# Three-stage kernel on one core: when the early table, the first expert block, the late ranks and slot 3's row turn run

## The chip, the cores and the metric

The kernel runs on one core of a Trainium2 chip. Its time is what the device takes for one execution, in microseconds; of several runs the median is given. The span of a profile is the time from the first to the last instruction of one execution.

## The reference, cut to what matters

```python
def _attn_ref(q, k, v, alpha):                 # 4 batches, 8 heads, 768 steps, head size 48
    for t in range(S):
        state = alpha[:, :, t, :, None] * state + np.einsum('bhd,bhe->bhde', k[:, :, t], v[:, :, t])
        y[:, :, t] = np.einsum('bhd,bhde->bhe', q[:, :, t], state)

def _moe_ref(x, w_gate, w_val, w_out, rms_g):  # 3072 tokens, 384 -> 1536 -> 384
    xn = x / np.sqrt(np.mean(x * x, axis=-1, keepdims=True) + 1e-06) * rms_g
    g = xn @ w_gate
    return g * (1.0 / (1.0 + np.exp(-g))) * (xn @ w_val) @ w_out

def _moe2_ref(x, w_gate, w_output_gate, w1, w2):  # 8 experts, 384 -> 1024 -> 384
    e_idx = np.argmax(x @ w_gate, axis=1)
    # gate_w: softmax probability of the chosen expert; eom: sigmoid(x @ w_output_gate)
    for e in range(E):
        mask = e_idx == e
        out[mask] = gate_w[mask, None] * eom[mask, e, None] * (np.maximum(x[mask] @ w1[e], 0.0) @ w2[e])
```

The three run one after the other. The last stage sends each token to one expert only, so the tokens have to be sorted by expert first.

## The kernel before

The kernel has two parts. Up to about 600 us it computes the attention and the gated layer in eight steps of three tiles of 128 tokens. In the last step (STEPS - 1) TensorE works on the gated layer alone, in twelve chunks of 18 matmuls with 384 columns (line 474) and then the output projection of three tiles (line 504). The order of every engine's work is written out by hand, and engines meet at semaphores only.

Every product is made in three passes to keep precision: each operand is split into an upper part (a rounded copy, made by ScalarE) and a lower part (the remainder, made by VectorE), and the passes are upper by upper, upper by lower, and lower by upper (`passes`, line 207).

Routing sorts the tokens. TensorE makes ranks of tokens by products with a triangular matrix and a matrix of ones. VectorE makes from them a row and a column of a table for each token: `is_row` (one 128 x 128 mark for each tile of tokens, `mark`, lines 1309 to 1313, counted by `rows_marked`) and `first_col` or `in_col`. A product of both over all tiles gives the table of token numbers. This happens twice. The early table covers the 21 tiles (EARLY) known before the last step: TensorE makes it (`early_table`, line 1118) inside the last step, behind chunk 10. It feeds slots 0 to 2. VectorE marks tiles 0 to 4, 5 to 10, 11 to 15 and 16 to 20 in four groups between its work on the chunks (line 1369). The late ranks (`late_ranks`, line 1127, two matmuls) and the late table (`late_table`, line 1134, 24 matmuls, inside the block of slot 2) cover the last three tiles and serve all other slots.

The second part works through 19 slots. A slot is a set of rows of one expert: wide slots (W, 256 rows, two tiles) and narrow ones (N, 128 rows), in the order WWWNWNWWNWNWWNWNWWN. For a slot GpSimd gathers the rows by an indirect DMA (line 1560), TensorE turns them (`turn_rows`, lines 1144 to 1155, three transposes a tile), ScalarE makes the upper turned rows (`rows_up`, lines 1024 to 1028, counted by `rows_hi`), VectorE the lower (`rows_lo`, lines 1462 to 1468, counted by `rt_copied`), and then follow the first product with w1 (`hidden_wide`, line 1157, eight groups of nine matmuls of 256 columns, or `hidden_narrow`, line 1180), the relu in two parts, and the second product with w2 (`output`, line 1203, 24 matmuls of 384 columns a tile). VectorE scales the result (line 1488) and GpSimd scatters it. SP loads each slot's w1 and w2, three slots ahead.

TensorE's order is: block of slot 0, row turn of slot 1, and then for each slot s the first product of slot s + 1, the row turn of slot s + 2, the output of slot s. In the pass s = 1 the row turn of slot 3 stands later, between the two output tiles, because its rows come from the late table. VectorE's order around it is: lower rows of slot 1, the late counts, the experts of all slots, then the lower weights and relus of slot 1, the columns of all tiles (`in_col`, line 1440), those of slot 2, and in between the token numbers of the late table (line 1447), for which GpSimd waits with the gather of slot 3.

Of the kernel before, what the change touches and what calls it, by code (L numbers as in the profile page):

```python
# [18 lines left out]
KC = DM // P  # L19
# [5 lines left out]
SLOT = 2 * P  # L25
WIDE = DM + 2 * EXPERTS
EC = EF // P
# [9 lines left out]
EARLY = UNITS - STEP_T  # L37
# [21 lines left out]
ROW_RING, RAW, EY_RING = 4, 3, 4  # L59
# [26 lines left out]
def build(nc, qka, v, wg, wv, wo, wo_turned, rms, wr, w1, w2, consts, out):  # L86
    F32, I32, F32R = mybir.dt.float32, mybir.dt.int32, mybir.dt.float32r
    ALU, ACT, AX = mybir.AluOpType, mybir.ActivationFunctionType, mybir.AxisListType
    with ExitStack() as ctx:
# [3 lines left out]
        def sem(name):  # L93
            return ctx.enter_context(nc.semaphore(name))
# [7 lines left out]
        def const(name, a=0, b=None):  # L102
            return con[:, OFFSET[name] + a:OFFSET[name] + (WIDTHS[name] if b is None else b)]
# [76 lines left out]
        rows_marked = sem("rows_marked")  # L180
# [8 lines left out]
        rows_hi = sem("rows_hi")  # L189
        rt_copied = sem("rt_copied")  # L190
# [16 lines left out]
        def passes(w_hi, w_lo, x_hi, x_lo):  # L207
            return (w_hi, x_hi), (w_hi, x_lo), (w_lo, x_hi)
# [19 lines left out]
        def shared(*layouts):  # L228
# [8 lines left out]
            if sizes[-1] < sizes[0]:  # L237
# [36 lines left out]


        projection, (_, landing), expert = shared(
            [("wo_hi", [P, FC, WIDE], F32R), ("wo_lo", [P, FC, WIDE], F32R), ("hid_hi", [P, FC, STEP_N], F32R),
             ("hid_lo", [P, FC, STEP_N], F32R)],
# [581 lines left out]
        def tiles_of(s):  # L860
            return 2 if wide[s] else 1
# [10 lines left out]
        def rows_landed(s):  # L872

            return 16 * sum(tiles_of(n) for n in range(s % ROW_RING, s + 1, ROW_RING))
# [5 lines left out]
        def eh_kept(s):  # L880

            return sum(4 if wide[n] else 2 for n in range(s + 1))
# [8 lines left out]
        def made_before(s):  # L891
            return made(s) - tiles_of(s)

        def rt_b(s):

            return (bank[6], bank[7]) if s == 0 else (bank[0], bank[1])

        eh_b = (bank[2], bank[3], bank[4], bank[5])
# [7 lines left out]
        with nc.Block() as block:  # L906
# [183 lines left out]
            def _(pe):  # L1090
# [19 lines left out]
                def early_ranks():  # L1110
# [4 lines left out]
                    pe.matmul(early_counts_b[:, 0:EARLY * EXPERTS], const("ones"), oh, start=True, stop=True)\  # L1115
                      .then_inc(ranks_ready, 1)

                def early_table():

                    pe.wait_ge(first_in_col, 1)  # L1120
                    pe.wait_ge(rows_marked, EARLY)
                    for t in range(EARLY):
                        mm = pe.matmul(early_table_b[:, 0:FIRST_COLS], is_row[:, t, :], first_col[:, t, :],  # L1123
                                       start=(t == 0), stop=(t == EARLY - 1))
                    mm.then_inc(first_table, 1)

                def late_ranks():

                    pe.wait_ge(onehot_ready, STEPS)
                    oh, n = onehot[:, late, :].rearrange("p t e -> p (t e)"), STEP_T * EXPERTS  # L1130
                    pe.matmul(late_b[:, 0:n], const("ones"), oh, start=True, stop=True)
                    pe.matmul(late_b[:, n:2 * n], const("before"), oh, start=True, stop=True).then_inc(ranks_ready, 1)

                def late_table():

                    pe.wait_ge(in_col_ready, 1)
                    pe.wait_ge(rows_marked, UNITS)
                    pe.wait_ge(rt_copied, FIRST_SLOTS)
                    for t in range(UNITS):
                        mm = pe.matmul(table_b[:, 0:COLS_LEFT], is_row[:, t, :], in_col[:, t, :],  # L1140
                                       start=(t == 0), stop=(t == UNITS - 1))
                    mm.then_inc(table_made, 1)

                def turn_rows(s):

                    pe.wait_ge(rows_in[s % ROW_RING], rows_landed(s))
                    if s == 1:
                        pe.wait_ge(y1_copied, STEP_T * STEPS)
                    elif s == FIRST_SLOTS:
                        pe.wait_ge(routed, 1)  # L1150
                    for k in range(KC):
                        for t in range(tiles_of(s)):
                            at = (SLOT * k + P * t) % 512
                            mm = pe.transpose(rt_b(s)[k // 2][:, at:at + P], rows[:, s % ROW_RING, t, P * k:P * k + P], ident)  # L1154
                    mm.then_inc(rt_ready, 1)

                def hidden_wide(s):
                    pe.wait_ge(rt_copied, s + 1)
                    for f in range(EC):
                        if f % (EC // 2) == 0:  # L1160
                            pe.wait_ge(w1_lo_done, 2 * s + f // (EC // 2) + 1)
                        if f % 2 == 0 and s > 0 and wide[s - 1]:

                            pe.wait_ge(eh_lo_done, eh_kept(s - 1) - 3 + f // 2)
                        elif f % 2 == 0 and s > 0 and f >= 4:
                            pe.wait_ge(eh_lo_done, eh_kept(s - 1) - 1 + (f // 2 - 2))
                        for k in range(KC):
                            for n, (wp, xp) in enumerate(passes(w1_hi[:, s % 2], w1_lo[:, s % RAW],
                                                                rows_t_hi, rows_t_lo)):
                                mm = pe.matmul(eh_b[f // 2][:, SLOT * (f % 2):SLOT * (f % 2 + 1)],  # L1170
                                               wp[:, f, k, :], xp[:, k, :],
                                               start=(k == 0 and n == 0), stop=(k == KC - 1 and n == 2))
                        if f % 2:
                            mm.then_inc(eh_ready, 1)
                        if s == 0 and f == 5:
                            late_ranks()
                        if s == FIRST_SLOTS - 1 and f == 4:
                            late_table()

# [15 lines left out]
                def turn_hidden(s):  # L1195
                    for half in range(2):
                        pe.wait_ge(hn_done, narrow_halves(s) - 1 + half)
                        for f in range(EC // 2):
                            at = EF // 2 * half + P * f
                            mm = pe.transpose(eh_b[2 + half][:, P * f:P * f + P], hn[:, at:at + P], ident)  # L1200
                        mm.then_inc(xt2_ready, 1)

                def output(s, t, ks=range(EC)):
                    o = made_before(s) + t
                    for k in ks:
                        if k == 0:
                            pe.wait_ge(eh_lo_done, eh_kept(s))
                            if o >= 2:
                                pe.wait_ge(ey_scaled, o - 1)
                            elif o == 1:  # L1210
                                pe.wait_ge(slots_known, 1)
                        if t == 0 and k % (EC // 2) == 0:
                            pe.wait_ge(w2_lo_done, 2 * s + k // (EC // 2) + 1)
                        for n, (hp, wp) in enumerate(passes(eh_hi, eh_lo, w2_hi[:, s % 2], w2_lo[:, s % RAW])):
                            mm = pe.matmul(ey_b[o % 2][:, 0:DM], hp[:, s % 2, k, P * t:P * t + P], wp[:, k, :],  # L1215
                                           start=(k == 0 and n == 0), stop=(k == EC - 1 and n == 2))
                    if ks[-1] == EC - 1:
                        mm.then_inc(ey_ready, 1)
# [2 lines left out]
                                                      lambda: turn_rows(0)))  # L1221
                hidden_wide(0)
                turn_rows(1)
                for s in range(SLOTS):
                    if s + 1 < SLOTS:
                        if wide[s + 1]:
                            hidden_wide(s + 1)
                        else:
                            hidden_narrow(s + 1)
                    late_rows = s + 2 == FIRST_SLOTS  # L1230
                    if s + 2 < SLOTS and not late_rows:
                        turn_rows(s + 2)
                    turn = s + 1 < SLOTS and not wide[s + 1]
                    if wide[s]:
                        output(s, 0)
                        if late_rows:
                            turn_rows(s + 2)
                        if turn:
                            turn_hidden(s + 1)
                        output(s, 1)  # L1240
                    else:
                        output(s, 0, range(EC // 2))
                        if turn:
                            turn_hidden(s + 1)
                        output(s, 0, range(EC // 2, EC))
# [402 lines left out]
```

## Time and profile before

| what | us |
|---|---|
| median of 3 runs | 890.62 |
| lowest and highest of them | 889.94, 891.43 |
| the profiled execution's own time | 892.73 |
| its span | 890.8 |
| TensorE busy | 859.6 |
| VectorE busy | 523.1 |
| ScalarE busy | 320.9 |
| GpSimd busy | 280.4 |

Busy time is the time in which an engine executes an instruction; what is left of the span is idle. The median and the profiled execution are different executions of the same program. The mean granted clock of TensorE over the span was 0.986 of full speed.

### The profile page before, as it was taken

To read this page: it belongs to the slowest core of one execution; us is meant where nothing else is said; L and a number is where in the kernel's file an instruction comes from. 1 tells how busy PE (TensorE), PEld (TensorE's weight loads), DVE (VectorE), ACT (ScalarE), POOL (GpSimd) and SP (SyncE) were. 2 spreads that over 40 slices of the span, in tenths; PEclk is the share of its full clock that TensorE was granted. 3 is DMA by queue.
4 is the path that set the end of the run, shared out by engine and by line. 5 is a ranking of instruction groups with operands and counts; after the bars stand their busy time and mean duration, and the time that the engine had idled before them with its cause. 6 is when DMAs were issued, how large, how long until landed. Compare 5 with 4: busy or idle time off the path is not lost. (4 is left out here: it accounts for less than half of the span.)

```text
span 890.8 us, 19028 instructions
## 1 busy us (share of the span) xinstructions
PE 859.6 (97%) x7924; PEld 823.7 (92%) x7924; DVE 523.1 (59%) x1057; ACT 320.9 (36%) x539; POOL 280.4 (31%) x279
## 2 busy tenths in 40 slices
PE   6689999999999999999999999999999999999997
PEld 3488999998999998999999999998999999999997
DVE  6688247337428517508607616739957767767762
ACT  2244223213213212213313312237347656656642
POOL 3445315315405403503513412230224324232301
PEclk9899999999999999999999999999999999999999
DMA  8643103103102202202201000084568666666720
GB/s 317 230 145 113 45 11 108 46 1 109 55 3 83 80 1 72 90 1 58 91 15 37 2 1 28 1 347 167 223 209 325 231 258 252 261 255 251 306 103 23
DMA packets 23628, 110.31 MB, mean 124 GB/s; under 512 B 3482, under 2 KB 11694, under 8 KB 18676
## 3 DMA queue, kind: packets, MB, share of 16 engines
q1 hardware_dynamic: 19428, 98.03, 30.4%
q0 software_dynamic: 3968, 10.84, 3.3%
q8 instruction: 65, 1.06, 0.5%
q14 instruction: 23, 0.19, 0.1%
q10 hardware_dynamic: 144, 0.20, 0.1%
HBM read 99.59 MB, written 10.83 MB: 124 GB/s over the span
## 5 line engine op out<-in xcount | busy, mean ns | idle before, releaser
L474 PE MATMUL bank<-xnt_hi,wgv_hi 128*128 128x384 f32 x576 | 201.2, 349 | 0.5 <-issue 0.3
L828 POOL TENSOR_TENSOR hid_lo<-h,hid_hi 128x384 fp32r<-128x384 f32 x96 | 99.4, 1036 | 311.4 <-ACT hid_hi L567 302.2
L474 PE MATMUL bank<-xnt_hi,wgv_lo 128*128 128x384 f32 x576 | 194.9, 338 | 0.0
L474 PE MATMUL bank<-xnt_lo,wgv_hi 128*128 128x384 f32 x576 | 194.4, 338 | 0.0
L741 DVE TENSOR_TENSOR sig<-bank,sig 128x384 f32<-128x384 f32 x96 | 53.0, 553 | 188.4 <-ACT sig L571 185.3
L474 PEld LDWEIGHTS bank<-xnt_hi,wgv_hi 128*128 128x128 f32 x576 | 109.7, 191 | 2.8 <-issue 0.7
L474 PEld LDWEIGHTS bank<-xnt_lo,wgv_hi 128*128 128x128 f32 x576 | 110.0, 191 | 0.0
L474 PEld LDWEIGHTS bank<-xnt_hi,wgv_lo 128*128 128x128 f32 x576 | 109.5, 190 | 0.0
L1569 POOL DMA_INDIRECT out<-ey,row_token x31 | 42.4, 1368 | 209.3 <-DVE ey L1488 197.9
L571 ACT ACTIVATE sig<-bank 128x384 f32<-128x384 f32 x96 | 47.3, 492 | 152.4 <-PE bank L474 152.4
L504 PE MATMUL bank<-wo_hi,hid_lo 128*128 128x400 f32 x288 | 99.5, 345 | 0.0
L504 PE MATMUL bank<-wo_lo,hid_hi 128*128 128x400 f32 x288 | 99.4, 345 | 0.0
L504 PE MATMUL bank<-wo_hi,hid_hi 128*128 128x400 f32 x288 | 98.9, 343 | 0.0
L1215 PE MATMUL bank<-w_hi,eh_hi 128*128 128x384 f32 x248 | 86.7, 349 | 0.0
L1170 PE MATMUL bank<-rows_t_hi,w_hi 128*128 128x256 f32 x288 | 82.2, 285 | 2.0 <-DVE rows_t_lo L1467 2.0
L1215 PE MATMUL bank<-w_hi,eh_lo 128*128 128x384 f32 x248 | 83.6, 337 | 0.0
L1453 DVE TENSOR_TENSOR w_lo<-w_raw,w_hi 128x1536 fp32r<-128x1536 f32 x38 | 66.6, 1754 | 28.3 <-ACT w_hi L1015 28.1
L1215 PE MATMUL bank<-w_lo,eh_hi 128*128 128x384 f32 x248 | 82.4, 332 | 0.0
L1170 PE MATMUL bank<-rows_t_hi,w_lo 128*128 128x256 f32 x288 | 81.9, 285 | 0.0
L1170 PE MATMUL bank<-rows_t_lo,w_hi 128*128 128x256 f32 x288 | 81.8, 284 | 0.0
L747 DVE TENSOR_TENSOR h<-bank,sig 128x384 f32<-128x384 f32 x96 | 53.5, 557 | 37.0 <-PE bank L474 35.1
L1459 DVE TENSOR_TENSOR w_lo<-w_raw,w_hi 128x1536 fp32r<-128x1536 f32 x38 | 65.9, 1750 | 8.2 <-ACT w_hi L1022 8.2
(196 smaller groups left out, 1583.3 us busy)
## 6 DMA issues: line engine op xcount, KB each, us to landing
w_raw<-w SPq DMA_DIRECT2D x38, 1536.0 KB, 9.3
unit<-qka SPq DMA_DIRECT2D x24, 768.0 KB, 5.1
x_rows<-y SPq DMA_DIRECT2D x24, 192.5 KB, 3.3
vals<-v SPq DMA_DIRECT2D x24, 192.0 KB, 2.6
y<-wo_turned SPq DMA_DIRECT2D x4, 576.0 KB, 4.4
landing<-wg SPq DMA_DIRECT2D x3, 768.0 KB, 6.9
landing<-wv SPq DMA_DIRECT2D x3, 768.0 KB, 7.5
landing<-wo SPq DMA_DIRECT2D x3, 576.0 KB, 3.9
```

Source lines behind the costliest of these rows:

```text
L474: mm = pe.matmul(gv_bank(k)[w][:, 0:STEP_N], wp[:, w, k, kc, :], xp[:, h, kc, :], start=(kc == 0 and n == 0), stop=(kc == KC - 1 and n == 2))
L504: mm = pe.matmul(to[:, 0:WIDE], hp[:, k, P * t:P * t + P], wp[:, k, :], start=(k == 0 and n == 0), stop=(k == FC - 1 and n == 2))
L571: act.activation(sig[:, k % 2, :], gv_bank(k)[0][:, 0:STEP_N], ACT.Sigmoid).then_inc(sig_ready, 1)
L741: dve.tensor_tensor(sig[:, k % 2, :], gv_bank(k)[0][:, 0:STEP_N], sig[:, k % 2, :], ALU.mult)\
L747: dve.tensor_tensor(h32[:, k % 2, :], gv_bank(k)[1][:, 0:STEP_N], sig[:, k % 2, :], ALU.mult)\
L828: pool.tensor_tensor(hid_lo[:, k, :], h32[:, k % 2, :], hid_hi[:, k, :].bitcast(F32), ALU.subtract)\
L1170: mm = pe.matmul(eh_b[f // 2][:, SLOT * (f % 2):SLOT * (f % 2 + 1)], wp[:, f, k, :], xp[:, k, :], start=(k == 0 and n == 0), stop=(k == KC ...
L1215: mm = pe.matmul(ey_b[o % 2][:, 0:DM], hp[:, s % 2, k, P * t:P * t + P], wp[:, k, :], start=(k == 0 and n == 0), stop=(k == EC - 1 and n = ...
L1453: dve.tensor_tensor(w1_lo[:, s % RAW, f], w1_raw[:, s % RAW, f], w1_hi[:, s % 2, f].bitcast(F32), ALU.subtract).then_inc(w1_lo_done, 1)
L1459: dve.tensor_tensor(w2_lo[:, s % RAW, f], w2_raw[:, s % RAW, f], w2_hi[:, s % 2, f].bitcast(F32), ALU.subtract).then_inc(w2_lo_done, 1)
L1569: pool.indirect_dma_start(out=out, out_offset=bass.IndirectOffsetOnAxis(ap=row_token[:, c:c + 1], axis=0), in_=ey[:, o % EY_RING, :], in_o ...
```

## The change

TensorE's order is changed in four places, and nothing else. The early table waits for 16 marks, makes 16 products, and waits for the other five marks there. `hidden_wide` waits for the upper rows only; in its first group (f = 0) the six products with upper rows come first, and then a wait for the lower rows and the three products with them. The late ranks move from inside slot 0's block to behind the row turn of slot 1. The row turn of slot 3 moves from between the two output tiles of slot 1 to the middle of the second.

```diff
                 def early_table():
 
                     pe.wait_ge(first_in_col, 1)
-                    pe.wait_ge(rows_marked, EARLY)
                     for t in range(EARLY):
+                        if t == 0:
+                            pe.wait_ge(rows_marked, MARKED_FIRST)      # 16
+                        elif t == MARKED_FIRST:
+                            pe.wait_ge(rows_marked, EARLY)
...
                 def hidden_wide(s):
-                    pe.wait_ge(rt_copied, s + 1)
+                    pe.wait_ge(rows_hi, s + 1)
...
-                        for k in range(KC):
-                            for n, (wp, xp) in enumerate(passes(w1_hi[:, s % 2], w1_lo[:, s % RAW],
-                                                                rows_t_hi, rows_t_lo)):
-                                mm = pe.matmul(eh_b[f // 2][:, SLOT * (f % 2):SLOT * (f % 2 + 1)],
-                                               wp[:, f, k, :], xp[:, k, :],
-                                               start=(k == 0 and n == 0), stop=(k == KC - 1 and n == 2))
+                        products = [(k, w, x) for k in range(KC)
+                                    for w, x in passes(w1_hi[:, s % 2], w1_lo[:, s % RAW], rows_t_hi, rows_t_lo)]
+                        if f == 0:
+                            products.sort(key=lambda product: product[2] is rows_t_lo)
+                        for n, (k, wp, xp) in enumerate(products):
+                            if f == 0 and n == 2 * KC:
+                                pe.wait_ge(rt_copied, s + 1)
+                            mm = pe.matmul(eh_b[f // 2][:, SLOT * (f % 2):SLOT * (f % 2 + 1)],
+                                           wp[:, f, k, :], xp[:, k, :],
+                                           start=(n == 0), stop=(n == len(products) - 1))
...
-                        if s == 0 and f == 5:
-                            late_ranks()
...
                 hidden_wide(0)
                 turn_rows(1)
+                late_ranks()
...
                     if wide[s]:
                         output(s, 0)
-                        if late_rows:
-                            turn_rows(s + 2)
                         if turn:
                             turn_hidden(s + 1)
-                        output(s, 1)
+                        if late_rows:
+                            output(s, 1, range(EC // 2))
+                            turn_rows(s + 2)
+                            output(s, 1, range(EC // 2, EC))
+                        else:
+                            output(s, 1)
```

## Rows read from the trace of the kernel before

**Rows 1.** The page's first part: busy time, share and instructions of each engine.

```profile
PE 859.6 (97%) x7924; PEld 823.7 (92%) x7924; DVE 523.1 (59%) x1057; ACT 320.9 (36%) x539; POOL 280.4 (31%) x279
```

**Rows 2.** Waits of TensorE: line, releaser, us in total, times, longest us.

```profile
PE bank L1170 <- DVE rows_t_lo L1467: 2.0, 1, 2.0
PE bank L1123 <- DVE is_row L1312: 1.0, 1, 1.0
```

**Rows 3.** Chain that ended last, in order of time: start us, us, what.

```profile
572.87 2.48 PE bank L1123 x21
575.35 4.79 PE bank L474 x18
...
600.47 6.31 PE bank L1170 x54
...
609.35 0.67 PE bank L1154 x6
...
612.02 10.23 PE bank L1170 x72
...
631.33 5.25 PE bank L1170 x45
636.59 2.58 PE bank L1140 x24
639.17 4.80 PE bank L1170 x27
643.97 4.21 PE bank L1215 x24
648.17 0.33 PE bank L1154 x3
648.50 4.21 PE bank L1215 x24
652.71 4.19 PE bank L1191 x18
...
666.85 8.41 PE bank L1170 x72
```

**Rows 4.** TensorE, three stretches: us, busy (matmuls), granted clock, DMA share, GB/s.

```profile
575.28:578.69 3.41, 3.41 (x12) 0.50 0.00 0
612.82:616.24 3.42, 3.42 (x18) 0.50 0.02 5
640.12:643.54 3.42, 3.42 (x18) 0.50 0.33 128
```

**Rows 5.** Timeline of VectorE: start us, us, line, operation, idle before.

```profile
567.56 2.07 DVE L1312 TENSOR_SCALAR is_row<-con,prow 128x128 fp32r<-128x128 f32 x5
...
570.67 2.05 DVE L1312 TENSOR_SCALAR is_row<-con,prow 128x128 fp32r<-128x128 f32 x5
...
610.94 0.69 DVE L1465 TENSOR_TENSOR rows_t_lo<-bank,rows_t_hi 128x512 fp32r<-128x512 f32 x1 [0.24 <-ACT rows_t_hi L1028]
611.55 0.41 DVE L1467 TENSOR_TENSOR rows_t_lo<-bank,rows_t_hi 128x256 fp32r<-128x256 f32 x1
...
633.20 0.81 DVE L1440 TENSOR_TENSOR in_col<-con,col 128x624 fp32r<-128x624 f32 x1
...
641.64 0.17 DVE L1447 TENSOR_SCALAR row_token<-bank 128x25 int32<-128x25 f32 x1
642.41 1.76 DVE L1459 TENSOR_TENSOR w_lo<-w_raw,w_hi 128x1536 fp32r<-128x1536 f32 x1 [0.59 <-ACT w_hi L1022]
```

**Rows 6.** Timeline of ScalarE: start us, us, line, operation, idle before.

```profile
610.53 0.38 ACT L1028 ACTIVATE rows_t_hi<-bank 128x256 fp32r<-128x256 f32 x1
```

**Rows 7.** Timeline of GpSimd around the first gathers behind the second table.

```profile
642.66 2.37 POOL L1560 DMA_INDIRECT rows<-x_rows,row_token  x1 [5.59 <-DVE row_token L1447]
645.34 0.97 POOL L1560 DMA_INDIRECT rows<-x_rows,row_token  x1 [0.31 <-issue]
```

**Rows 8.** Gathers issued between 642 and 645 us: issue to landing.

```profile
DMA to landing us min/median/max: 4.5/4.5/4.5
```

More of the change, by code:

```diff
@@ L1116, in early_ranks @@
                       .then_inc(ranks_ready, 1)
+                MARKED_FIRST = 16
                 def early_table():
                     pe.wait_ge(first_in_col, 1)
-                    pe.wait_ge(rows_marked, EARLY)
                     for t in range(EARLY):
+                        if t == 0:
+                            pe.wait_ge(rows_marked, MARKED_FIRST)
+                        elif t == MARKED_FIRST:
+                            pe.wait_ge(rows_marked, EARLY)
                         mm = pe.matmul(early_table_b[:, 0:FIRST_COLS], is_row[:, t, :], first_col[:, t, :],
```

## Prediction

> **What bounds the kernel now.** I read the page's busy line first: TensorE is busy 97% of the span, nobody else above 59% [rows 1]. So time can come only from places where TensorE stands still or runs below its full clock. The view of its waits gives those places: behind the attention part there are just two, 1.0 us ahead of the early table (line 1123, released by a mark of VectorE) and 2.0 us ahead of the second slot's first matmuls (line 1170, released by the lower rows) [rows 2]. The chain of waits, read in order of time, shows TensorE's own instructions end to end from 572.87 to the last slot apart from that second wait [rows 3]. The pace of the same block differs there: 72 matmuls take 10.23 us at 612.02 and 8.41 us at 666.85, 27 take 4.80 us at 639.17 where 27/72 of 8.41 is 3.15, and 18 take 4.79 us at 575.35. The windows say why: in three stretches of 3.4 us the granted clock is 0.50, that is 1.2 instead of 2.4 GHz [rows 4]. Ahead of the first stood the idle 1.0 us and the 21 narrow matmuls of the early table (2.48 us), ahead of the second six transposes (0.67 us) and the idle 2.0 us, ahead of the third the 24 narrow matmuls of the late table (2.58 us), with no idle time [rows 2, 3].
>
> **Working: what is taken away.**
> Early table. Marks 0 to 15 are made by 567.56 + 2.07 = 569.63, the last five by 570.67 + 2.05 = 572.72 [rows 5]. TensorE arrives at 572.87 - 1.0 = 571.87 [rows 2, 3]. One table matmul takes 2.48/21 = 0.118 us, so 16 of them reach to 573.76, past the last mark by 1.04 us. The 1.0 us goes whole, and the second wait is met on arrival. Term: -1.0.
>
> Late ranks. Block 0 takes from 600.47 to 609.35, 8.88 us; the same 72 matmuls without the two rank products and the change-over take 8.41 [rows 3]. They cost 0.47 us there. They now stand behind the row turn of slot 1, where TensorE has to wait anyway. The turn then ends at 610.02 - 0.47 = 609.55, the ranks at about 610.02; the upper rows are there at 610.94 [rows 5] - 0.47 = 610.47 (they follow the turn). The cover is 0.45 us longer than the work; without it the 0.47 would come back. VectorE asks for the ranks only behind the lower rows, at 611.5, so nobody waits for them later than now. Term: -0.47.
>
> Upper rows first. ScalarE finishes the upper rows at 610.53 + 0.38 = 610.91 [rows 6], VectorE the lower at 611.55 + 0.41 = 611.96, TensorE resumes at 612.02 [rows 3, 5]. Both move 0.47 earlier with the turn; VectorE was idle 0.24 us before its first half, so most of its own queue is not in the way, and the rest moves with TensorE's last block. TensorE starts at 610.47, does the six products with upper rows in 6 x 8.41/72 = 0.70 us, and stands from 611.17 to 611.55 for the lower ones. Then 66 instead of 72 matmuls remain. Term: -0.70. In all later wide slots the rows are long there; only the order of nine products changes and one wait is added, twelve times. A wait inside an accumulation group isn't priced by its own row; the nearest is the output block of 24 matmuls, which takes 4.21 us at 643.97 with such a wait half way (the lower w2) and 4.21 us at 648.50 without [rows 3]. I take 0. Above, a restart that nothing covers is bounded by 0.15 us (mark ended 572.72, matmul 572.87 [rows 3, 5]), 12 x 0.15 = 1.8 us; below, no order of equal products gains, so 0.
>
> The direct terms make -2.17 us.
>
> **The clock.** The three slow stretches cost 4.79 - 18 x 4.21/24 = 1.63 us, 10.23 - 8.41 = 1.82 us and 4.80 - 3.15 = 1.65 us, together 5.10 [rows 3]. The quiet time ahead of the second shrinks from 2.69 us to turn 0.67 + ranks 0.47 + wait 0.45 = 1.59 us, shorter than anything that stands ahead of a slow stretch in this trace; I take it that this one goes (-1.82). The one ahead of the first shrinks from 3.48 to 2.48 us, which is no less than the third has (2.58), so those two stay possible. Bounds of the clock term: 0 and -5.10.
>
> **Slot 3's row turn, and what is late next.** The profiled execution comes to -2.17 - 1.82 = -3.99 before the late table. The queues of the other engines don't move as much: from 611.55 VectorE works through a backlog and moves only by 1.0 + 0.47 = 1.47. Its column marks are then ready at 633.20 + 0.81 - 1.47 = 632.54, TensorE asks for them at 636.59 - 3.99 = 632.60: just in time, up to 0.1 lost. The second table's row numbers are written at 641.81 [rows 5]; GpSimd starts the gather 0.85 later, it lands 4.5 us after its start, at 647.16 [rows 7, 8]. Now TensorE comes at 648.17, 1.0 us after that. Moved by 1.5 to 1.8 us (TensorE's relu for it comes earlier, VectorE's queue sets the rest) it lands at about 645.5. Were the turn left where it was, TensorE would be there at 648.17 - 3.99 = 644.18 and lose 1.3 us. The change puts 12 more output matmuls, 2.10 us, ahead of it: arrival 646.28, no wait. Behind it stand only the other 12, 2.10 us, before slot 3 needs both row halves; the way from a turn's end through ScalarE and VectorE took 611.96 - 610.02 = 1.94 us for a slot of two tiles [rows 3, 5] and should be shorter for slot 3's one, so the move costs 0, at worst 0.3.
> The wait is back when TensorE gains more: with the third slow stretch gone too it comes at 644.63 and waits 0.9. This also says what the present kernel loses when its clock stays full: with both later stretches gone it would reach the turn 3.47 us earlier with a margin of 1.0, and wait some 2.1 us.
> Here a page bears on it. The first gather's descriptor work took 2.37 us and lay over VectorE's 1.76 us at 642.41; the next took 0.97 [rows 5, 7]. The Trainium skill, SBUF — State Buffer, "SBUF: two separate sides", says that a VectorE instruction which holds the port pair shared with GpSimd locks it out until it ends, some 620 ns of work then taking 3100. The trace goes the same way (2.37 against 0.97). By that rule a gather that starts at 641 falls under the same instruction again and could land 3100 - 2370 ns, 0.7 us, later than I have it (an estimate from that page's figure).
>
> **Against the median.** The profiled execution took 892.73, the median is 890.62, 2.11 less. I read it as one or two of the three slow stretches missing in a usual run, each worth 1.63 to 1.82 less what the turn of slot 3 then waits (1.0 free, the rest lost). After the change the same account gives, from 892.73: both remaining stretches 888.74 (-3.99); only the first 888.0 (-3.99 - 1.65 + 0.9); only the last 887.1; none 886.4. The middle of the four, 887.6, is my value, 3.0 below the median of before.
>
> **The rivals.**
> A: the idle time goes but the slow stretch behind slot 1's turn stays (the transposes and two narrow products are as quiet as a wait). For it: the third stretch came without any idle time [rows 3, 4]. Against it: 1.59 us is short. Then the direct terms alone: 890.62 - 2.17 = 888.5.
> B: the time before the late table is given back, since VectorE's backlog sets the marks of the columns and the gather; the turn waits in spite of its new place. For it: the tie at 632.5 and the margin of 0.8 us at 645.5. Price 1 to 2 us: 889.1.
> C, slower: the wait inside the first group empties TensorE's pipeline in each of twelve wide slots. It decides from 0.26 us each (12 x 0.26 = the 3.0 forecast), and at 0.4 us the time is 892.4. Against it: 4.21 and 4.21 us [rows 3]. The Trainium skill, TensorE: Matmul & The Clock Gate, "Architectural detail", says that the queue can pull weight loads ahead of matmuls in flight. If the wait bars that, each slot pays an uncovered load; the trace's rows with and without a mid-group wait don't show it.
> D, no change: all three slow stretches come in each run of the new kernel, as in the profiled one of before: 892.73 - 2.17 = 890.6.
>
> **How the numbers follow.** Forecast 0.62, A 0.18, B 0.10, D 0.06, C 0.04. The range 885.8 to 889.6 takes the forecast's four cases with 0.6 below them for a turn that doesn't wait, A and B, and leaves C and D out. What a measurement can tell from no change is 0.2%, 1.8 us: faster means below 888.84. The forecast is that, of A and B (0.28) some 0.19 are: 0.81. Same takes the rest of A and B and D, 0.15; slower C, 0.04.
>
> **What would show it.** In the new profile the waits of TensorE should list none for the early table, and at the second slot two short ones, one for the upper rows (0.4 to 0.5 us) and one for the lower (0.3 to 0.4 us), in place of 2.0. Block 0 should take 8.41 us. Behind slot 1's turn the granted clock should stay 1.00 and the block take about 8.8 us with its wait inside. Slot 3's turn should show a wait of 0 to 1 us on the gather, and the wide blocks later should still take 8.41 us; 8.5 or more would speak for C. The prediction is wrong if TensorE now waits over 1.5 us at the columns or at slot 3's turn, or if the clock falls in more places than before.

## The result and the profile after

The changed kernel took 884.47 us (median of 12 runs, 881.01 to 887.35), the kernel before beside it 889.51 (12 runs, 886.40 to 894.85). The ratio is 0.9942 with a 95% interval of 0.992 to 0.9964: it is faster, by about 5 us. The forecast was 887.6 with a range from 885.8; the time lies 1.3 us under that range. A second series of 12 runs gave 885.54 against 888.60 (ratio 0.9972, 0.9953 to 0.999). The profiled execution of the changed kernel took 884.55 us, its span is 882.6. One execution of a variant below (early table spread) took 1055.81 us at a mean granted clock of 0.75; it is left out of all ratios and means, which compare fast executions only.

The chain of waits of the changed kernel, in order of time (start us, us, what), answers to [rows 3]:

```profile
569.21 2.24 PE bank L1128 x21
571.45 3.23 PE bank L474 x18
...
595.01 8.41 PE bank L1179 x72
603.42 0.67 PE bank L1159 x6
...
606.09 7.98 PE bank L1179 x66
614.07 0.66 PE bank L1159 x6
```

```profile
628.40 2.58 PE bank L1145 x24
630.98 4.81 PE bank L1179 x27
...
642.09 0.33 PE bank L1159 x3
642.42 2.11 PE bank L1222 x12
644.53 4.20 PE bank L1198 x18
...
658.67 8.41 PE bank L1179 x72
```

The early table (line 1128) now starts without a wait and takes 2.24 us instead of 1.0 + 2.48; the 18 matmuls behind it take 3.23 instead of 4.79. Slot 0's block takes 8.41 instead of 8.88. The late table at 628.40 and the 27 matmuls behind it are as before (2.58 and 4.81). Slot 3's turn stands at 642.09 in the middle of the output tile, and later wide blocks still take 8.41.

TensorE around the second slot (start us, us, line, operation, idle before):

```profile
603.25 0.82 PE L1159 MATMUL bank<-con,rows 128*128 128x128 f32 x6
603.91 0.30 PE L1136 MATMUL bank<-onehot,con 128*128 128x24 f32 x2
604.05 0.38 PE L1137 MATMUL bank<-onehot,con 128*128 128x24 f32 x2
605.03 0.38 PE L1179 MATMUL bank<-rows_t_hi,w_hi 128*128 128x256 f32 x1 [0.60 <-ACT rows_t_hi L1028]
...
605.72 0.28 PE L1179 MATMUL bank<-rows_t_hi,w_lo 128*128 128x256 f32 x1
606.09 0.62 PE L1179 MATMUL bank<-rows_t_lo,w_hi 128*128 128x256 f32 x3
```

Row turn, late ranks, then 0.60 us of idle time until the upper rows are there, six products at once, and the three with lower rows from 606.09. Between 590 and 670 us the view of TensorE's waits holds this one line, where the kernel before had 2.0 us [rows 2]:

```profile
PE bank L1179 <- ACT rows_t_hi L1028: 0.6, 1, 0.6
```

The granted clock of three stretches: behind the early table, slot 1's block, and behind the late table (us, busy, clock, DMA share, GB/s), against [rows 4]:

```profile
571.45:574.68 3.23, 3.23 (x19) 1.00 0.00 0
605.03:614.07 9.04, 8.95 (x74) 1.00 0.01 3
630.89:634.30 3.41, 3.41 (x17) 0.50 0.75 313
```

Of the three slow stretches of [rows 4] only the last is there. That is the prediction's case "only the last": it was put at 892.73 - 5.62 = 887.1, and the profiled execution took 884.55. The missing 2.6 us are not in the changed part at all, as the next views show.

### The profile page after: what moved, and what is told of

Same layout as the page of the kernel before. It is cut to its first block, busy times and chain, and to the rows that moved or that the text cites. A ratio compares the mean times of both kernels' runs of the same rounds, so it can differ in the third digit from the quotient of the medians.

```text
span 882.6 us, 19028 instructions
## 1 busy us (share of the span) xinstructions
PE 853.8 (97%) x7924; PEld 818.8 (93%) x7924; DVE 521.3 (59%) x1057; ACT 321.2 (36%) x539; POOL 279.5 (32%) x279
## 4 chain that ended last, share of the span: by engine, by line
PE 92%; issue 1%; DVE 0%; POOL 0%; ACT 0%; POOLq 0%
PE bank L474 33%; PE bank L504 18%; PE bank L1222 15%; PE bank L1179 12%; PE bank L1198 3%; PE bank L366 2%; PE bank L410 2%; PE bank L405 1%; PE bank L1159 1%; PE bank L374 1%; PE bank L396 1%; PE bank L428 1%; PE bank L1207 1%; PE bank L1145 0%; PE bank L1128 0%
## 5 line engine op out<-in xcount | busy, mean ns | idle before, releaser
L1179 PE MATMUL bank<-rows_t_hi,w_hi 128*128 128x256 f32 x288 | 80.3, 283 | 0.6 <-ACT rows_t_hi L1028 0.6
L1179 PE MATMUL bank<-rows_t_hi,w_lo 128*128 128x256 f32 x288 | 80.1, 282 | 0.0
L1179 PE MATMUL bank<-rows_t_lo,w_hi 128*128 128x256 f32 x288 | 76.7, 282 | 0.1
```

## The experiments

Two theories were set against each other. Theory 1: the direct terms are sized right, and the rest of the gain, and the miss, is clock and what an execution happens to lose elsewhere. Theory 2: one part gives more than I sized. Since executions of one kernel differ by up to 10 us, I use two numbers besides the ratio. Each run lists its span and mean granted clock; (1 - clock) x span is taken as the time lost to the clock, since a stretch at half clock loses half its length. It is an estimate: it also counts a slow stretch in which TensorE has nothing to do, as in the last 1.5 us of the profile of before (889.30 to 890.80: clock 0.50, TensorE busy 0.00). The time less this loss is called the rest. All are means over the runs, with 95% intervals.

The variants were run in two series on different chips, each with its own runs of the kernel before: 35 in the first (table, upper rows, turn kept, wait filled) and 31 in the second (the others). The rest of before is the same in both, 878.8 us, but its loss is not: 10.9 ± 0.8 and 9.6 ± 0.7 us. So the last column sets the loss against before in the same series. The row of the change takes the 12 runs of the result and the 12 of the second series, against all 66, since the runs of before beside the result have no clock on record.

| kernel | runs | mean us | lost to the clock | rest | rest against before | loss against before, same series |
|---|---|---|---|---|---|---|
| before | 66 | 889.1 | 10.3 ± 0.5 | 878.8 ± 0.3 | | |
| the change, all runs | 24 | 884.8 | 8.7 ± 0.7 | 876.1 ± 0.4 | -2.7 ± 0.5 | (-1.6 ± 0.8 against all) |
| early table alone | 12 | 887.0 | 9.4 ± 0.8 | 877.6 ± 0.5 | -1.2 ± 0.6 | -1.4 ± 1.0 |
| upper rows first alone | 12 | 889.5 | 11.4 ± 1.5 | 878.2 ± 0.5 | -0.7 ± 0.5 | +0.5 ± 1.6 |
| late ranks alone | 12 | 887.1 | 9.5 ± 1.0 | 877.6 ± 0.7 | -1.2 ± 0.7 | 0.0 ± 1.2 |
| change, slot 3's turn kept | 12 | 885.0 | 8.0 ± 1.0 | 877.0 ± 0.9 | -1.9 ± 0.9 | -2.9 ± 1.2 |
| before, wait filled | 12 | 887.9 | 9.4 ± 1.0 | 878.6 ± 0.9 | -0.3 ± 0.9 | -1.5 ± 1.2 |
| the change again (second series) | 12 | 885.3 | 8.9 ± 1.0 | 876.4 ± 0.4 | -2.5 ± 0.5 | -0.6 ± 1.2 |
| change, early table spread | 11 | 883.5 | 7.3 ± 1.1 | 876.2 ± 0.7 | -2.6 ± 0.7 | -2.3 ± 1.2 |
| change, both tables spread | 8 | 883.3 | 6.5 ± 1.4 | 876.8 ± 1.4 | -2.1 ± 1.4 | -3.1 ± 1.5 |

**Early table alone.**

```diff
-                    pe.wait_ge(rows_marked, EARLY)
                     for t in range(EARLY):
+                        if t == 0:
+                            pe.wait_ge(rows_marked, 16)
+                        elif t == 16:
+                            pe.wait_ge(rows_marked, EARLY)
```

> The kernel before with the early table's wait split in two groups, and nothing else. Theory 1 (the direct terms are as sized, and the rest of the gain is clock): the 1.0 us wait ahead of the early table goes; the slow stretch behind it, 1.63 us, comes in fewer executions, since only the table's 2.3 to 2.5 us stand ahead of it. Time against before: -1.0 to -2.2 us. Theory 2 (the rest of the gain is not clock, but lies in one part that I sized too small): this part gives -1.0 or less, and another part carries the missing 2 us.

Measured 886.87 us, ratio 0.9977 (0.9955 to 1.0); rest -1.2 us. Its chain of waits (start us, us, what):

```profile
569.56 2.24 PE bank L1126 x21
571.79 4.79 PE bank L474 x18
...
608.47 8.67 PE bank L1173 x72
```

The wait is gone and the table takes 2.24 us instead of 2.48, so the part is worth 1.0 + 0.24. The 18 matmuls behind it still take 4.79 us: a slow stretch came with the 21 narrow matmuls ahead of it and no wait. Slot 1's block takes 8.67, not 10.23, though this kernel has the whole 2.0 us wait ahead of it: that slow stretch doesn't come in every execution of a kernel that has the wait. The 8.67 is also the price of the block at full clock behind an idle TensorE, 0.26 us above the 8.41 that it takes where nothing stands ahead of it.

**Upper rows first alone.**

```diff
-                    pe.wait_ge(rt_copied, s + 1)
+                    pe.wait_ge(rows_hi, s + 1)
...
+                        if f == 0:
+                            products.sort(key=lambda product: product[2] is rows_t_lo)
...
+                            if f == 0 and n == 2 * KC:
+                                pe.wait_ge(rt_copied, s + 1)
```

> The kernel before with the upper rows first in group 0 of each wide slot, late ranks and row turn of slot 3 where they were. Theory 1: the wait at slot 1 falls from 2.0 us to 0.9 for the upper rows and about 0.3 for the lower; direct term -0.7 us, and the slow stretch behind it (1.82 us) in fewer executions: -0.7 to -2.5 in all, less what slot 3's turn then waits. Theory 2: the order of the six products gives more than 0.7 us in each wide slot: blocks of later wide slots under 8.41 us.

Measured 890.0 us, ratio 1.0006 (0.9982 to 1.003). Its rest is 0.7 ± 0.5 us lower, as sized; the time lost to the clock is no lower (+0.5 ± 1.6), so the part of the expectation that counted on fewer slow stretches isn't borne out. Its waits between 590 and 670 us:

```profile
PE bank L1174 <- ACT rows_t_hi L1028: 1.0, 1, 1.0
```

The 2.0 us wait has become 1.0. In this profile the block behind it ran at full clock, and the blocks of later wide slots take 8.41 us as before, so the order itself gives nothing there.

**Late ranks alone.**

```diff
                 hidden_wide(0)
                 turn_rows(1)
+                late_ranks()
...
-                        if s == 0 and f == 5:
-                            late_ranks()
```

> The kernel before with the late ranks behind slot 1's row turn, and nothing else. Theory 1: block 0 takes 8.41 instead of 8.88 us, the ranks hide in the wait of slot 1, which falls from 2.0 to about 1.6 us; -0.47 us without the clock, and the number of slow stretches hardly changes. Theory 2: if another part carries the missing gain it shows here as more than 1 us.

Measured 887.32 us, ratio 0.9989 (0.9966 to 1.0011). Its chain of waits:

```profile
594.90 8.41 PE bank L1170 x72
603.31 0.67 PE bank L1154 x6
...
605.99 8.67 PE bank L1170 x72
```

Block 0 takes 8.41 us, 0.47 less, and the wait at slot 1 falls from 2.0 to 1.7 us. The rest says -1.2 ± 0.7, which reaches to 0.5; by the trace no second gain is there.

**The change with slot 3's turn kept between the two output tiles.**

> The changed kernel with slot 3's row turn back between the two output tiles. Theory 1: TensorE comes at the turn 2.1 us earlier than in the changed kernel, and waits there for the gather: 0.2 us where the stretch behind the late table is slow (arrival 2.1 us before 642.09, landing 640.2), about 1.8 us where it is not. Time 0.2 to 1.8 us above the changed kernel. Theory 2 (the turn's place is worth nothing): no wait, same time as the changed kernel.

Measured 885.34 us, ratio 0.9949 (0.9923 to 0.9976); rest 877.0 against 876.1 of the change. The turn in its timeline:

```profile
639.08 0.55 PE L1159 MATMUL bank<-con,rows 128*128 128x128 f32 x3 [1.77 <-DMA rows<-x_rows,row_token]
```

In this execution the stretch behind the late table was not slow, and TensorE stood 1.77 us at the turn for the gather, as expected for this case. In the mean of the rest the kept turn costs 0.8 ± 0.9 us against the change, and in the whole time 0.2 ± 1.7: that the move pays over many executions isn't shown, only that without it TensorE waits in an execution such as this one.

**Before with its wait filled.**

```diff
                 hidden_wide(0)
                 turn_rows(1)
+                pe.wait_ge(w1_lo_done, 4)
+                for n in range(16):
+                    pe.matmul(bank[6][:, 0:2 * P], w1_hi[:, 1, n % EC, 0, :],
+                              w1_hi[:, 1, n % EC, 0:2, :].rearrange("p k n -> p (k n)"), start=True, stop=True)
```

> The kernel before, with 16 matmuls of 256 columns, whose product nobody reads, behind slot 1's row turn, where TensorE waits 2.0 us. They take 16 x 0.117 = 1.87 us at the full clock, so they cost nothing by themselves. Theory 1 (a quiet TensorE brings the slow stretch): the clock stays at 1.00 behind them, the block of slot 1 takes 8.41 instead of 10.23 us whenever before has it slow; time against before -0.9 to -1.8 us, less what slot 3's turn waits. Theory 2 (the slow stretch comes from elsewhere): the block stays at 10.23 us in the profile, time as before.

Measured 887.78 us, ratio 0.9975 (0.9953 to 0.9996); rest -0.3 ± 0.9, lost to the clock -1.5 ± 1.2 against before in the same series. The windows of the filled wait and of the block behind it, and slot 3's turn:

```profile
609.70:612.50 2.80, 2.69 (x24) 1.00 0.03 10
612.50:616.00 3.50, 3.50 (x31) 1.00 0.00 0
616.00:621.00 5.00, 5.00 (x45) 1.00 0.13 46
```

```profile
646.57 0.55 PE L1154 MATMUL bank<-con,rows 128*128 128x128 f32 x3 [1.12 <-DMA rows<-x_rows,row_token]
```

The clock stays at 1.00, and TensorE, 1.8 us earlier than in the profile of before, waits 1.1 us for the gather. That is the limit of the kernel before which the prediction named (there put at some 2.1 us with both later stretches gone, as they are here; it came to 1.1). But the kernel with the late ranks alone and the one with the early table alone had no slow stretch there either, so this one profile doesn't prove that the filling did it; the mean is in its favour and no more.

**The changed kernel again.**

> The changed kernel once more, beside the next three. Theory 1: its time less half of its slow microseconds stays 2.5 to 3.3 us under the same figure of before (direct terms 2.17 and the place of slot 3's turn), its slow time 3 to 6 us under that of before. Theory 3 (the five microseconds were chance of one series): a ratio over 0.997.

885.54 us, ratio 0.9972 (0.9953 to 0.999). That lies just over the 0.997 which I had set as the sign of chance; but the interval leaves out 1, and the rest is 2.4 ± 0.5 us under before in the same series, so there is a gain, smaller than in the first series. The loss is only 0.6 ± 1.2 us lower, 1.3 us of slow time where I expected 3 to 6. Over the 24 runs the mean gain is 4.3 ± 1.1 us. Its waits at slot 1 show both of the short ones, 0.6 and 0.2 us where the prediction had 0.4 to 0.5 and 0.3 to 0.4:

```profile
PE bank L1179 <- ACT rows_t_hi L1028: 0.6, 1, 0.6
PE bank L1179 <- DVE rows_t_lo L1478: 0.2, 1, 0.2
```

**Early table spread among the last chunk.**

```diff
+                            if last and k == FC - 1:
+                                early_table(9 * w + 3 * kc + n)
...
-                if last and k == 10:
-                    early_table()
...
+                    for t in ([2 * place, 2 * place + 1] if place < 3 else [place + 3]):
```

> The changed kernel with the 21 narrow matmuls of the early table put one or two at a time between the 18 wide ones of the last chunk. Same work. Theory 1: TensorE is never quiet there, the slow stretch behind the early table never comes; 1.6 us less in the executions that had it (by the profiles so far about every second), so 0.5 to 1.2 us under the changed kernel in the mean. Rival: the narrow products among the wide ones cost more than in a row (each change of shape 0.1 us, 21 x 0.1), and it is up to 1.5 us slower.

Measured 883.95 us, ratio 0.9948 (0.9926 to 0.997). The windows of the last chunk with the table in it, and of the late table and what follows:

```profile
571.50:577.00 5.50, 5.50 (x41) 1.00 0.01 3
631.00:637.00 6.00, 6.00 (x54) 1.00 0.86 352
```

**Both tables spread.** Besides, the 24 matmuls of the late table, one behind each wide matmul from group 5 on:

```diff
+                            if s == FIRST_SLOTS - 1 and f >= 5:
+                                late_table(9 * (f - 5) + n)
...
-                        relu_lo(s + 1, 2)
                         if s == 1:
                             late_rows()
+                        relu_lo(s + 1, 2)
```

> As the one before, and the 24 narrow matmuls of the late table stand one by one between the wide ones of groups 5 to 7 of slot 2's block; VectorE writes the row numbers before its third relu of that slot, not behind it. Theory 1: neither slow stretch comes; the table is complete 3 us later, the gather of slot 3 lands about when TensorE asks for it (0 to 1 us of wait). 0.5 to 1.5 us under the variant with only the early table spread. Rival: the later table makes slot 3's turn wait 1.5 us or more and eats the gain.

Measured 883.45 us (8 runs), ratio 0.995 (0.9922 to 0.9977). Windows of the early table, slot 1 and the late table:

```profile
570.00:576.00 6.00, 6.00 (x43) 1.00 0.01 3
604.40:615.00 10.60, 9.91 (x84) 1.00 0.01 5
629.00:636.00 7.00, 7.00 (x60) 1.00 0.78 324
```

The clock is 1.00 in all of them (the late table of the first variant stands in a row as in the changed kernel, where it is not always slow: 6 of the 9 profiles with the late table in a row have the slow stretch). The spreading costs nothing that shows: in the first variant the output projection starts 30.9 us behind the early ranks (576.88 and 545.94), in the changed kernel 31.0 (574.52 and 543.51, there at full clock too), so the rival's price for mixed shapes falls. The loss to the clock goes down from 8.9 us (the change in the same series) to 7.3 and 6.5, by 1.6 ± 1.4 and 2.4 ± 1.6. In the whole time both are faster than the kernel before; the 1.7 and 2.0 us by which their means lie under the change in the same series are within their intervals (± 1.8 and ± 2.5), so a better kernel is likely but not shown. Nor is it shown that spreading the second table gives the 0.5 to 1.5 us expected: its mean is 0.3 us under that of the first variant. No wait stands at its row turn of slot 3.

## Why the prediction was wrong

**The step that failed is "Against the median".** I read the 2.11 us by which the profiled execution exceeded the median as slow stretches of the changed part missing in a usual run, hung all four cases on 892.73, and so forecast a gain of 3.0 us from a sum that comes to 3.99. But executions also differ ahead of that part, in code that is the same in all these kernels. Where TensorE starts the early ranks is a mark for it. Before:

```profile
546.21 0.45 PE L1114 MATMUL bank<-onehot,con 128*128 128x168 f32 x2
```

After:

```profile
543.51 0.45 PE L1114 MATMUL bank<-onehot,con 128*128 128x168 f32 x2
```

Upper rows alone, and before with its wait filled:

```profile
540.53 0.45 PE L1114 MATMUL bank<-onehot,con 128*128 128x168 f32 x2
```

```profile
546.57 0.45 PE L1114 MATMUL bank<-onehot,con 128*128 128x168 f32 x2
```

From 540.53 to 546.57: 6 us of spread in ten profiles, and the profile I worked from lies 0.4 under the top and 2.5 over the mean of the ten (543.7), more than the whole 2.11. Part of the spread is clock, but ahead of the changed part. Two slow stretches of before (us, busy, clock, DMA share, GB/s):

```profile
63.30:66.70 3.40, 3.40 (x13) 0.50 1.04 398
356.80:360.20 3.40, 3.40 (x13) 0.50 0.24 63
```

In the same windows the profile of the upper rows alone has clock 1.00, which makes about 3.4 of the 5.7 us between these two; what makes the others is open. Between the profiles of before and after 2.70 of the 8.2 us of span lie ahead of the mark. From the mark to the end before took 344.59 us and after 339.09, 5.50 less, where the prediction's terms for this case give 2.17 + 1.82 + 1.63 = 5.62. The median of three runs, 890.62, was itself high: 66 runs give a mean of 889.1. From there the whole 3.99 would have led to 885.1, where the changed kernel's mean is 884.8. That close hit would have been partly luck, as the clock term below shows.

**Direct terms: nearly right.** Forecast -2.17. The table gave -1.24 (1.0, and 0.24 because a table that needn't restart is shorter) and the ranks -0.47. For the upper rows, compare executions at full clock: from the end of slot 1's turn to the end of its block the kernel with the late ranks alone takes 603.98 to 614.66, 10.68 us, and the changed kernel 604.09 to 614.07, 9.98 us. That is -0.70, as sized. Together -2.41, and the rest, which fell by 2.7 ± 0.5, agrees; it leaves nothing that must be put down to the place of slot 3's turn. So no part carries much more than its size in the prediction; the table's 0.24 us is the only excess.

What the prediction had too small is the restart of TensorE behind idle time. It bounded it by 0.15 us; the block behind 2.0 us of idle time takes 8.67 instead of 8.41, so 0.26. In the changed kernel 66 matmuls behind the wait inside the group take 606.09 to 614.07, 7.98 us, not 7.71: 0.27. The kernel before pays it at the same place. That is rival C's mechanism, but only where TensorE really stands: the block at 658.67 takes 8.41.

**Clock: one term too large, its place only partly right.** The prediction's 1.82 us for the stretch in slot 1's block holds that restart; against a block at full clock it costs 10.23 - 8.67 = 1.56 us, and the one behind the early table 4.79 - 3.23 = 1.56. With the direct terms that makes 5.53 of the measured 5.50. I had taken the stretch in slot 1's block as there in the median and gone after. It came in one of three profiles of kernels that wait there for the lower rows with nothing put in the wait (before; not with the table alone, and not with the ranks alone, whose wait is 1.7 us) and in none of the seven others. The one behind the early table came in seven of eight profiles where the table stands in a row, the wait removed or not; the profile of after is the exception. Over many runs the loss fell by 1.6 ± 0.8 us, about one stretch, but before alone differs by 1.3 ± 1.0 between the two series. Which stretches carry the mean loss isn't settled by these runs: against its own series the early table alone lowered it by 1.4 ± 1.0, while the ranks alone and the upper rows alone show no drop (0.0 ± 1.2 and +0.5 ± 1.6).

**Slot 3's turn: right, with a larger margin.** The forecast had the gather land 0.8 us ahead of TensorE; it landed at 636.33 + 3.9 = 640.23, 1.86 us ahead of 642.09. The slow stretch behind the late table, which holds TensorE back by 1.65 us, is in this profile; where it isn't, with the early table spread, the gather landed at 639.12 + 3.8 = 642.92, 0.4 us ahead of the turn at 643.35.

```profile
636.33 1.69 POOL L1571 DMA_INDIRECT rows<-x_rows,row_token  x1 [5.20 <-DVE row_token L1458]
```

```profile
DMA to landing us min/median/max: 3.9/3.9/3.9
```

The 0.7 us by which the gather could have been later, an estimate from the Trainium skill, SBUF — State Buffer, "SBUF: two separate sides", didn't come: the descriptor work took 1.69 us, not more than 2.37, as it started later in VectorE's instruction (0.93 us behind its start, 0.25 before).

**Rivals.** A (only direct terms) and D (no change) are ruled out by the mean gain of 4.3 ± 1.1 us, where A's terms give 2.17 and D's 0; B fell, as no wait stands at the columns or at the turn; C's 0.27 us stands at slot 1 and not in the later wide slots, which take 8.41 us.

## What to carry to other kernels

Work the sum from one execution's trace, but set it against the median only after asking how much the unchanged part varies from execution to execution; take the difference to the median from there first. Price an edit in a part that a clock stretch follows with and without the stretch, and read mean clock and time of all runs together: their split told 2.7 us of waits from 1.6 us of clock where the times alone scattered by 10. Compare the loss to the clock only within one series. Measure what a slow stretch costs against the same block at full clock behind the same idle time, or the restart is counted in it. When a wait on the bounding engine goes, look at once for what that engine asks for next from a slower queue: with slot 3's turn left in its place TensorE stood 1.77 us there.

## What the runs showed of the hardware

The first gather behind the late table takes longer the longer VectorE's instruction beside it still runs. VectorE in the changed kernel:

```profile
635.32 0.17 DVE L1458 TENSOR_SCALAR row_token<-bank 128x25 int32<-128x25 f32 x1
635.40 1.75 DVE L1470 TENSOR_TENSOR w_lo<-w_raw,w_hi 128x1536 fp32r<-128x1536 f32 x1
```

That instruction ends at 637.15 and the gather's descriptor work at 638.02, 0.87 us later. In the kernel before they end at 644.17 and 645.03, 0.86 apart [rows 5, 7], though the work took 1.69 us in one and 2.37 in the other. That is the lock of which the Trainium skill, SBUF — State Buffer, "SBUF: two separate sides", speaks: GpSimd gets on when VectorE's instruction has ended. The traces agree: in all ten profiles this gather's work ends 0.85 to 0.87 us behind VectorE's instruction, though it starts 0.25 to 0.93 us into it. So a start while VectorE is near its end is worth as much as an earlier one.

A wait inside an accumulation group of matmuls costs nothing that shows when it is already met (8.41 us for the block at 658.67), and 0.27 us beyond the waiting when it is not (7.98 us for 66 matmuls instead of 7.71). A wait ahead of a group costs about the same, 0.26 us (8.67 instead of 8.41), so the inner wait is no dearer than an outer one.
